# Attention and two mixtures of experts in one kernel: transposes in 64-row halves, the gate of two steps at once, and work moved in three places

## The diff under test

Six things are changed.

- `turn`: each head's 128 x 120 tile is turned in two halves of 64 rows, to two banks (4 for the first halves, 5 for the second), in place of one transpose; `pT` is laid out by half, then head.
- The gate: `xTs` and `lgp` hold two steps. `gate_parts` and `gate_sum` run once in two steps, on 256 columns; `keep_parts` and `take_logits` too. `g_out` counts pairs, and `flip` waits for a pair's logits only in every second step, otherwise for `x_kept`.
- VectorE: the preferences of the first 20 steps (`prefer`) and their hits (`first_hits`) stood ahead of the normalizations of steps 22 and 23; they now stand behind those of steps 21 and 22.
- The slot inputs: the last addition of the block's sum to `acc` is left out. ScalarE copies the block's sum to SBUF, and the slot inputs are two accumulated products, `acc` with `faded * fade` and the block's sum with `faded`.
- The combination: left halves of tiles were combined in the order 0 to 5, (second layer, experts 3 to 7), 6 to 8, (spread), 9 to 11. They are now 0 to 5, (experts 3 and 4), 6 to 8, (experts 5 to 7), 9, (spread), 10 and 11.
- One `twice` tile is added and a gap in SBUF is shortened by it.

```diff
-        pT = [sb(att, f"pT{i}", [P, H, P]) for i in range(2)]
+        pT = [sb(att, f"pT{i}", [P, 2 * H, 64]) for i in range(2)]
-        xTs = [sb(att, f"xTs{i}", [P, DC, P]) for i in range(2)]
-        lgp = [sb(att, f"lgp{i}", [P, P]) for i in range(2)]
+        xTs = [sb(att, f"xTs{i}", [P, DC, 2 * P]) for i in range(2)]
+        lgp = [sb(att, f"lgp{i}", [P, 2 * P]) for i in range(2)]
...
@@ TensorE, turn
                 for i in range(H):
-                    t = nc.tensor.transpose(ps[0:KC, 4 + i // 4, (i % 4) * P:(i % 4) * P + P], sc[n % 3][:, i, :],
-                                            ident[:, :])
+                    for wh in range(2):
+                        q = slice(64 * wh, 64 * wh + 64)
+                        t = nc.tensor.transpose(ps[0:KC, 4 + wh, i * 64:(i + 1) * 64], sc[n % 3][q, i, :], ident[q, q])
                 t.then_inc(s["transposed"], 1)
@@ weigh
-                               lhsT=pT[n % 2][0:KC, i, 64 * wh:64 * wh + 64],
+                               lhsT=pT[n % 2][0:KC, wh * H + i, :],
@@ flip
                 if n > 0:
-                    pe.wait_ge(s["g_out"], n)
+                    pe.wait_ge(s["x_kept"], n)
+                if n > 1:
+                    pe.wait_ge(s["g_out"], n // 2)
@@ gate
-                pe.wait_ge(s["x_kept"], n + 1)
+                pe.wait_ge(s["x_kept"], 2 * m + 2)
                 for c in range(DC):
-                    i = mm(ps[32 * c:32 * c + 32, 7, 0:P], lhsT=wgate[:, c, :], rhs=xTs[n % 2][:, c, :],
+                    i = mm(ps[32 * c:32 * c + 32, 7, 0:2 * P], lhsT=wgate[:, c, :], rhs=xTs[m % 2][:, c, :],
                            start=True, stop=True)
...
-                pe.wait_ge(s["part_kept"], n + 1)
-                mm(ps[:, 7, P:P + E], lhsT=lgp[n % 2][:, :], rhs=sel32[:, 0:E], start=True,
-                   stop=True).then_inc(s["gated"], 1)
+                pe.wait_ge(s["part_kept"], m + 1)
+                for i in range(2):
+                    g = mm(ps[:, 7, 2 * P + i * E:2 * P + (i + 1) * E], lhsT=lgp[m % 2][:, i * P:(i + 1) * P],
+                           rhs=sel32[:, 0:E], start=True, stop=True)
+                g.then_inc(s["gated"], 1)
@@ TensorE's loop over the steps
+                gating = n > 0 and n % 2 == 0
                 if n > NN - 4:
                     weigh(n)
-                    gate_parts(n - 1)
-                    gate_sum(n - 1)
-                else:
-                    if n > 0:
-                        gate_parts(n - 1)
+                if gating:
+                    gate_parts(n // 2 - 1)
+                if n <= NN - 4:
                     weigh(n)
-                    if n > 0:
-                        gate_sum(n - 1)
+                if gating:
+                    gate_sum(n // 2 - 1)
@@ ScalarE's loop
-                if n > 1:
-                    take_logits(n - 2)
+                if n > 2 and n % 2 == 1:
+                    take_logits(n // 2 - 1)
                 keep(n)
...
-                if n > 0:
-                    keep_parts(n - 1)
+                if n > 0 and n % 2 == 0:
+                    keep_parts(n // 2 - 1)
@@ VectorE's loop
                 if n > 0:
                     keep_x(n - 1)
-                if n == NN - 2:
-                    dve.wait_ge(s["g_out"], EARLY)
-                    prefer(0, EARLY, early_go)
-                if n == NN - 1:
-                    early_go(first_hits(0, EARLY))
                 if n + 3 < NN:
                     masks(n + 3, n)
                 norms(n)
+                if n == NN - 3:
+                    dve.wait_ge(s["g_out"], EARLY // 2)
+                    prefer(0, EARLY, early_go)
+                if n == NN - 2:
+                    early_go(first_hits(0, EARLY))
@@ slot inputs: TensorE
-            pe.wait_ge(s["soft_added"], E)
+            pe.wait_ge(s["sum_kept"], 1)
+            pe.wait_ge(s["s_step"], 8)
             for c in range(DC):
-                t = mm(ps[:, 5, c * SLOTS:(c + 1) * SLOTS], lhsT=acc[R, c * P:(c + 1) * P], rhs=faded[R, :],
-                       start=True, stop=True)
+                mm(ps[:, 5, c * SLOTS:(c + 1) * SLOTS], lhsT=acc[R, c * P:(c + 1) * P], rhs=twice[R, :],
+                   start=True, stop=False)
+                t = mm(ps[:, 5, c * SLOTS:(c + 1) * SLOTS], lhsT=hs[R, 1, c * P:(c + 1) * P], rhs=faded[R, :],
+                       start=False, stop=True)
@@ ScalarE
+            act.wait_ge(s["soft_summed"], E)
+            a.copy(hs[R, 1, :], ps[R, 4, :]).then_inc(s["sum_kept"], 1)
@@ VectorE
-            soft_add(E - 1)
             dve.wait_ge(s["s_act"], 1)
             go(w.tensor_scalar(faded[R, :], sel32[R, :], fin[R, 1:2], None, ALU.mult))
             dve.wait_ge(s["soft_step"], 2 * E + 1)
             go(w.tensor_scalar(massed[R, :], faded[R, :], mass[R, 0:1], None, ALU.mult))
+            dve.wait_ge(s["soft_exped"], 2 * E)
+            go(w.tensor_scalar(twice[R, :], faded[R, :], fade[R, 0:1], None, ALU.mult))
@@ the combination: TensorE
             first_halves(0, 6)
-            layer2(1, 3, E)
+            layer2(1, 3, 5)
             first_halves(6, 9)
+            layer2(1, 5, E)
+            first_halves(9, 10)
             spread_slots(1)
-            first_halves(9, HALVED // 2)
+            first_halves(10, HALVED // 2)
@@ ScalarE and VectorE, the copies of the combined tiles
-            halves(0, 0, 6)
+            halves(0, 0, 10)
             keep_slots(1)
-            halves(0, 6)
+            halves(0, 10)
...
-            halves(0, 1, 9)
+            halves(0, 1, 11)
             take_spread(1)
-            halves(0, 9)
+            halves(0, 11)
```

More of the change, by code:

```diff
@@ L199, in program @@
         fin = sb(end, "fin", [P, 3])
+        twice = sb(end, "twice", [P, SLOTS])
         dens = sb(end, "dens", [P, SLOTS])
@@ L204, in program @@
         sinT = sb(end, "sinT", [P, DC, SLOTS])
-        _gap = sb(end, "gap", [P, ROUTED // 4 - (4 * DC * F - 4 * TB * DM) // 4 - 464])
+        _gap = sb(end, "gap", [P, ROUTED // 4 - (4 * DC * F - 4 * TB * DM) // 4 - 496])
         w2a = sb(end, "w2a", [P, DC * F])
@@ L235, in program @@
           rows_in0 rows_in1 rows_in2 w1_in w2_in filled drained soft_step tops_step tops_ready soft_exped soft_summed soft_added
-          y_turned y_kept y_scored l_kept l_turned l_out e_turned e_kept
+          y_turned y_kept y_scored l_kept l_turned l_out e_turned e_kept sum_kept
           units_in last1_in lg_out lg_in comb_step comb_shifted s_step s_act s_pe pair_used
@@ L352, in _ @@
                 sp.wait_ge(x_out[i], 16 * (NN // XB))
-            sp.wait_ge(s["g_out"], NN)
+            sp.wait_ge(s["g_out"], NN // 2)
             for u in range(4):
@@ L502, in _ @@
                 means(b)
-            pool.wait_ge(s["g_out"], NN)
+            pool.wait_ge(s["g_out"], NN // 2)
             g.memset(acc[:, :], 0.0)
@@ L640, in join_windows, with gate_parts, gate_sum @@
                    ).then_inc(s["vsum_done"], 1)
-            def gate_parts(n):
-                if n == 0:
+            def gate_parts(m):
+                if m == 0:
                     pe.wait_ge(s["wgate_in"], 16)
-                pe.wait_ge(s["x_kept"], n + 1)
+                pe.wait_ge(s["x_kept"], 2 * m + 2)
                 for c in range(DC):
-                    i = mm(ps[32 * c:32 * c + 32, 7, 0:P], lhsT=wgate[:, c, :], rhs=xTs[n % 2][:, c, :],
+                    i = mm(ps[32 * c:32 * c + 32, 7, 0:2 * P], lhsT=wgate[:, c, :], rhs=xTs[m % 2][:, c, :],
                            start=True, stop=True)
                 i.then_inc(s["part_done"], 1)
-            def gate_sum(n):
-                pe.wait_ge(s["part_kept"], n + 1)
-                mm(ps[:, 7, P:P + E], lhsT=lgp[n % 2][:, :], rhs=sel32[:, 0:E], start=True,
-                   stop=True).then_inc(s["gated"], 1)
+            def gate_sum(m):
+                pe.wait_ge(s["part_kept"], m + 1)
[3 more added lines that the diff above has]
+                g.then_inc(s["gated"], 1)
             score(0)
@@ L687, in _ @@
             flip(NN - 1)
-            gate_parts(NN - 1)
-            gate_sum(NN - 1)
-            pe.wait_ge(s["g_out"], NN)
+            gate_parts(NN // 2 - 1)
+            gate_sum(NN // 2 - 1)
+            pe.wait_ge(s["g_out"], NN // 2)
             pe.wait_ge(s["const_step"], made["all"])
@@ L929, in _ @@
             pe.wait_ge(s["units_in"], 16 * UNITS)
-            pe.wait_ge(s["s_step"], 10)
+            pe.wait_ge(s["s_step"], 11)
             def hidden(pair):
@@ L1039, in keep, with keep_parts, take_logits @@
                     act.wait_ge(s["pv_done"], n - 1)
-                a.copy(pT[n % 2][0:KC, :, :], ps[0:KC, 4:6, :].rearrange("p a (b c) -> p (a b) c", c=P)
+                a.copy(pT[n % 2][0:KC, :, :], ps[0:KC, 4:6, :].rearrange("p a (b c) -> p (a b) c", c=64)
                        ).then_inc(s["pT_ready"], 1)
-            def keep_parts(n):
-                act.wait_ge(s["part_done"], n + 1)
-                if n > 1:
```

(22 more changed lines are left out.)

## What the kernel has to compute

```python
# attention: 4 batches, 8 heads, 768 positions, 64 wide; block 32, window 16
k_sum = k.reshape(B, H, nb, block, D).max(axis=3)
v_sum = v.reshape(B, H, nb, block, D).mean(axis=3)
scores_all = concat([where(|i - j| < window, scale * q @ k.T, -1e9), scale * q @ k_sum.T + log(block)])
a = exp(scores_all - max); a = a / (sum(a) + 1e-9)
x = a @ concat([v, v_sum])                       # 3072 tokens x 512

# first mixture: every token to one of 8 experts, at most 384 tokens each
logits = x @ w_gate
order = np.argsort(-logits.flatten())
for idx in order:                                # greedy, best logit first
    tok, e = idx // E, idx % E
    if assigned[tok] >= 0 or counts[e] >= cap: continue
    assigned[tok] = e; counts[e] += 1
out[mask_e] = relu(x[mask_e] @ w1[e]) @ w2[e]

# second mixture, soft: 32 slots, 4 an expert
logits = x @ phi
slot_input = softmax_over_tokens(logits).T @ x   # 32 x 512
slot_out[e] = relu(slot_input[e] @ w1[e]) @ w2[e]
return softmax_over_slots(logits) @ slot_out     # 3072 x 512
```

## Baseline

| | |
|---|---|
| median of 3 runs | 657.5 us (657.28 to 658.0) |
| profiled execution: its time | 659.25 us |
| profiled execution: its span | 657.5 us |
| mean granted TensorE clock | 0.956 |
| TensorE matmuls busy | 590.0 us (90%) |
| VectorE busy | 295.8 us (45%) |
| ScalarE busy | 203.1 us (31%) |
| chain that ended last | TensorE 78%, VectorE 10%, ScalarE 4% |

### Profiler output for the unedited kernel

The page is one execution under the profiler, slowest core; times in us unless marked ns, Lnnn a source line. Parts: engine busy times, 40 slices in busy tenths (PEclk is TensorE's granted clock), DMA queues, the critical chain, the costliest instruction groups (busy, mean ns, idle before and its releaser), DMA issues.

```text
span 657.5 us, 12861 instructions
## 1 busy us (share of the span) xinstructions
PE 590.0 (90%) x4750; PEld 337.0 (51%) x4750; DVE 295.8 (45%) x1125; ACT 203.1 (31%) x683; POOL 116.6 (18%) x157
## 2 busy tenths in 40 slices
PE   3899999842399999999999999999999999998993
PEld 2667777631255464455455445546446546544453
DVE  4868687656735524534733633552440220002323
ACT  4978888810111031032022113113103104111113
POOL 5717433010200202202102022020210110102000
PEclk9999999975589999999999999999999999998997
DMA  8976761148522260550343322223043236306998
GB/s 355 413 295 242 253 251 51 66 172 376 191 110 93 84 256 4 177 233 25 144 160 130 128 72 106 108 69 129 18 162 128 67 113 256 121 11 259 384 374 290
DMA packets 22302, 112.97 MB, mean 172 GB/s; under 512 B 2608, under 2 KB 9392, under 8 KB 15600
## 3 DMA queue, kind: packets, MB, share of 16 engines
q1 hardware_dynamic: 16032, 98.97, 38.6%
q0 software_dynamic: 2768, 7.08, 3.8%
q10 hardware_dynamic: 3456, 6.29, 2.5%
HBM read 99.35 MB, written 12.98 MB: 171 GB/s over the span
## 4 chain that ended last, share of the span: by engine, by line
PE 78%; DVE 10%; ACT 4%; issue 3%; DMA 2%; POOL 1%; DVEq 0%; ACTq 0%; SPq 0%; POOLq 0%
PE ps L815 28%; PE ps L847 24%; ACT sc L1031 3%; PE ps L938 2%; DVE hit L1403 2%; PE ps L964 2%; PE ps L612 2%; PE ps L583 2%; PE ps L593 2%; PE ps L705 2%; PE ps L749 1%; PE ps L756 1%; PE ps L622 1%; PE ps L977 1%; PE ps L632 1%
## 5 line engine op out<-in xcount | busy, mean ns | idle before, releaser
L815 PE MATMUL ps<-xT,w1s 128*128 128x384 f32 x512 | 192.1, 509 | 0.0
L847 PE MATMUL ps<-w2s,hT 128*128 128x512 f32 x384 | 174.7, 600 | 0.0
L815 PEld LDWEIGHTS ps<-xT,w1s 128*128 128x128 f32 x512 | 90.7, 192 | 47.3 <-issue 5.4
L847 PEld LDWEIGHTS ps<-w2s,hT 128*128 128x128 f32 x384 | 69.8, 190 | 71.5 <-issue 69.2
L1089 ACT ACTIVATE hT<-ps 128x384 f32<-128x384 f32 x92 | 43.6, 489 | 158.9 <-PE ps L815 146.6
L1031 ACT ACTIVATE sc<-sc,nmax 128x120 f32<-128x120 f32 x192 | 73.6, 390 | 3.2 <-DVE nmax L1236 3.2
L520 POOL DMA_INDIRECT xg<-x_rows,idx x24 | 29.1, 1211 | 199.5 <-DVE idx L1371 166.2
L1089 ACT ACTIVATE yb<-ps 128x512 f32<-128x512 f32 x24 | 14.3, 597 | 123.0 <-PE ps L847 123.0
L1236 DVE CUSTOM_DVE_ANT_0 sc<-ps,mask 128x120 f32<-128x120 f32 x192 | 41.3, 273 | 8.7 <-PE ps L583 5.8
L1403 DVE TENSOR_TENSOR hit<-rm,piv 128x768 bf16<-128x768 f32 (+1 forms) x35 | 39.1, 1119 | 1.2
L1089 ACT ACTIVATE xT<-ps 128x384 f32<-128x384 f32 (+2 forms) x32 | 14.1, 490 | 78.4 <-PE ps L749 41.2
(11 more groups left out here) (247 smaller groups left out, 676.5 us busy)
## 6 DMA issues: line engine op xcount, KB each, us to landing
w1s<-w SPq DMA_DIRECT2D x8, 2048.0 KB, 7.5
w2s<-w SPq DMA_DIRECT2D x8, 2048.0 KB, 7.5
units<-v SPq DMA_DIRECT2D x7, 2048.0 KB, 11.8
units<-v SPq DMA_DIRECT2D x10, 1024.0 KB, 10.5
vwin<-vw SPq DMA_DIRECT2D x8, 1024.0 KB, 12.8
x_rows<-xo ACTq DMA_DIRECT2D x24, 256.0 KB, 4.0
vwin<-vw SPq DMA_DIRECT2D x2, 2048.0 KB, 12.3
out<-units SPq DMA_DIRECT2D x16, 256.0 KB, 3.3
```

What stands on the lines that cost most here:

```text
L815: i = mm(ps[:, 2 + fc % 2, 0:CAP], lhsT=w1s[:, c, fc * P:(fc + 1) * P], rhs=xT[:, c, :], start=c == 0, stop=c == DC - 1)
L847: i = mm(ps[:, 4 + j, :], lhsT=hT[:, fc, j * P:(j + 1) * P], rhs=w2s[:, fc, :], start=fc == 0, stop=fc == FC - 1)
```

## A guess before measuring

The prediction took TensorE as full in the attention steps, with ScalarE close behind at 4.6 of 4.9 us. Gains of 5 + 3.5 + 0.2 + 1 = 9.7 us gave 648 us, range 642 to 654.

## Timing with the edit

About level: a run takes 0.37% less time than it did.

The kernel after takes 656.45 us (median of 12 runs, 654.07 to 658.62) against 657.8 us for the kernel before on the same chips (656.68 to 660.28). The ratio is 0.9963, with a 95% interval of 0.9947 to 0.998: faster, by 0.37%, which is 2.4 us of this kernel. The two medians themselves are 1.35 us apart; the ratio fits the last nine of the twelve runs of the kernel before, whose median is 658.88 us. Forecast were 9.7 us. The profiled execution spans 655.4 us, 2.1 less than before.

What follows compares the result with a forecast made beforehand.

Steps and rivals of the forecast that it cites:

- TensorE is full, so what it gives up shortens the step: Attention steps: TensorE gives up 0.3 to 0.5 us each, ScalarE then ends the step; 0.25 us over 20 steps, 5 us.
- The halves of the transposes take 0.6 to 0.8 us: Turning in each attention step: sixteen 64-column transposes take 0.6 to 0.8 us, against 1.1 for eight with 128 columns.
- The gate costs 0.2 us a step less: Attention steps: the gate's parts for two steps cost about what one costs now, saving 0.2 us a step.
- Preferences and hits out of the way, 3.2 us, and 0.3 us of waiting: Attention's tail: both fill VectorE's idle time behind normalizations, 3.2 us; transposes no longer wait for a gate copy, 0.3 more.
- The addition left out gives 0.2 us: Slot inputs: an addition of some 0.6 us goes, four matmuls of about 0.2 come; 0.2 us is left.
- Tiles combined earlier are stored earlier, 1 us: End of the kernel: tiles combined earlier start their stores earlier, an estimated gain of 1 us.

## Review

### Why the prediction was right about the sign and wrong about the size

The main cause of the measured outcome, 2.4 us (ratio 0.9963) where 9.7 were forecast: 21 attention steps, for which 5 us were forecast, took 101.74 us before and 101.70 after, because a ring of waits through VectorE, 4.35 us long, sets two in three of them, and because the doubled gate lengthened the six others by more than the halves of the transposes had saved there (0.44 us against 0.26 in a step that joins the windows' sums, 0.37 against nothing in one that sums the windows).

What gain there is shows in the traces at the end of the attention, 1.7 us: 1.1 since the early hits no longer stand ahead of the last normalization, and 0.65 since the last turning of x no longer waits for a copy of logits. The repeated runs don't part the gain so clearly. With the early preferences and hits alone put back the kernel took 657.94 us, 0.9993 of the kernel before (0.997 to 1.0017); with whole heads turned again it took 658.2 us, 1.0014 (0.9995 to 1.0033). Each of the two takes the gain away, so they don't add up, and the first interval overlaps the 0.9947 to 0.998 of the whole change.

**"TensorE is full, so what it gives up shortens the step": the step that failed.** The forecast gave 0.25 us a step for this over 20 steps. It put the limit of all steps at TensorE, from an average over 30 us, and ScalarE next at 4.6 us of 4.9. The average mixed three kinds of steps. Two in three were plain and already took 4.35 to 4.63 us, at or below the "limit" of ScalarE. Their floor is a ring of scores, eight maxima, normalization and turning of x, 4.35 us, in which neither the transposes of the exponentials nor the gate stands. After the change all undisturbed plain steps stand at 4.35 to 4.38, and TensorE, which was relieved of 8 us between 30 and 120 us, waits 8.9 us for the normalization. A store of zeros on VectorE in that ring, 0.27 us long, made plain steps 0.21 us longer and left the other kinds alone, which shows that VectorE's work stands in the ring; that it closes through TensorE's scores and turning of x is read from the chain. The same work of TensorE in another order, scores ahead of the turning of x, took 662.74 us: it put the gate into the ring and made two steps 9.17 us long for 8.7, so no run has yet taken the ring away.

**"The halves of the transposes take 0.6 to 0.8 us": right.** Sixteen take 0.61 us, for 0.92 to 1.04 before. But they pay only in a step that TensorE sets. With the halves alone the steps that join the windows' sums fell from 5.17 to 4.91 us, and those that sum the windows did not move from 6.85: there, in the chain, the next turning of x waits for ScalarE, which copies the sums and then the logits. That kernel as a whole took 659.76 us, 1.002 of the one before (0.9997 to 1.0043).

**"The gate costs 0.2 us a step less": right on the average, wrong in its place.** All steps with window work are even, and the doubled gate is worked in even steps. There TensorE does 0.64 + 0.54 us of gate for 0.43 + 0.32 before. Join steps went from 4.91 (halves alone) to 5.35 us, windows steps from 6.85 to 7.22; the odd steps, relieved of all gate work, were held by the ring and gave nothing. With the gate in the odd steps instead, join steps take 4.58 and windows steps 6.8 to 6.9 us, and the kernel is at 0.9944 (0.9915 to 0.9972). Freed of the gate, windows steps then waited for loads and copies of keys and values, 1.2 to 1.3 us at a time. Over the stretch the whole change thus has: 1.7 us won in plain steps, most of them at 4.5 to 4.6 before, and 1.3 in one that had held a pause, against 0.55 lost in three join steps, 1.2 in three windows steps, and 1.28 in one step with a pause of TensorE.

**"Preferences and hits out of the way, 3.2 us, and 0.3 us of waiting": half of the 3.5.** From the last block of scores to the first product with the hits it took 22.34 us and now 20.63, 1.7 less. The 1.67 us of preferences had cost nothing: they ended at 131.88 us, but the weighted sum that waits for the normalization behind them began at 134.07, when ScalarE's copy of the turned exponentials was there. Only the hits were in the way: the last weighted sum ended at 135.22 us and its normalization began at 136.34, 1.1 us later, for 0.1 us now. With both put back the last normalization came 0.8 us later behind the last block of scores. The wait for the logits' copy was worth 0.65 us, twice the forecast: the last turning of x began 0.70 us behind its normalization, and now 0.05. That the preferences alone were free is read from the trace, not tried by itself.

**"The addition left out gives 0.2 us": 0.05.** From the last score of the slots' logits to the slots' first layer it took 7.59 us before (595.09 to 602.68), and 7.54 after.

**"Tiles combined earlier are stored earlier, 1 us": nothing.** Neither this nor the addition was tried by itself; both are read from the traces. From the slots' first layer to the end it took 54.8 us before, 55.0 after, and 55.0 in the kernel with the halves alone, which has the old order. The last stores fill the DMA engines to the end (share 0.93 over the last 13.5 us before, 0.95 over the last 11.6 after), so only their start counts. It hangs on the second layer for the right halves, and tiles 6 to 8, 1.1 us, were put ahead of the last part of that. The first of these stores was issued 42.9 us after the slots' first layer began, and now 43.4 after. In between, from 640 to 643.8 us, the DMA engines were busy for 0.43 of the time.

**Also missed:** 0.45 us of the 2.67 won by then were lost before the first expert. The second of its three gathers of rows landed 4.78 us after its issue (170.68 us), hardly ahead of the third, so that eight transposes in place of four stood behind the last landing, 1.97 us for 1.12.

**Left open.** Why the clock fell when it did (below), and the difference between the 0.9963 of the change and the 1.0014 with whole heads turned again: 0.5%, some 3 us, with intervals that do not overlap, while stretch and end of the attention differ by 0.8 us in the traces and the spans not at all (655.1 against 655.4). The medians, 658.2 and 656.45, were set against different runs of the kernel before. The halves may thus be worth more than these single traces show.

### What to carry to other kernels

Here a mean busy share near 100% did not make TensorE the limit of every step. Write down the distance from step to step, sort the steps by kind, and find in each kind the ring of waits that closes on itself; here a saving outside of that ring turned into idle time. When work of two steps is lumped into one, see what else stands in that step: here the pair's gate fell on just the steps that TensorE did set. In the last stage, which DMA fills to the end, ask first what the start of the last stores waits for. And before the difference of two traces is put down to a change, see whether it arises behind the first instruction that was changed: here 0.92 of the 2.1 us arose ahead of it.

### What the runs showed of the hardware

**The clock at the end of the attention.** TensorE's granted clock fell from full, 2.4 GHz, to half, 1.2 GHz, at quite different places: by the shares of the windows view at about 138.6 us in the kernel before, 139.6 after, 141.3 with whole heads turned again, 136.6 with the gate in the odd steps, 133.6 with the preferences put back and 128.2 with the halves alone, while the engine's work there was nearly the same. At half clock a weighted sum took 1.97 us for 1.15, and the last turning of x with the two gate stages behind it 3.30 us for 1.97. The early fall goes with the 1.8 us that the halves alone lost behind the last scores. From 124 to 128 us TensorE was busy for 2.96 of 4 us there, for 3.04 in the kernel before and for 2.42 in the kernel after, which kept their clock for another ten us and more: the busy time just ahead doesn't tell which falls.

**Pauses inside a stream of matmuls.** In the kernel after TensorE stopped for 0.96 us at 71.2 us in the middle of one weighted sum, with no wait on a semaphore between its matmuls; with the halves alone for 1.87 us, up to 71.44 us, after the first of 32 score matmuls. In both, a transfer of 16 KB on an instruction queue ran shortly before: from 69.70 to 70.63 us and from 69.03 to 69.96 us. The kernel before had one such pause, of 0.84 us up to 41.12 us, behind a transfer from 38.72 to 39.82 us. But in the kernel after 16 such transfers ran between 20 and 120 us, and TensorE paused twice (the other pause took 0.35 us). The Trainium skill ("Runtime: NRT & Kernel Launch", Instruction fetch mechanics) says that instructions are fetched in blocks of 16 KiB and that the cost is "mostly hidden". The size agrees with this case's transfers (16384 bytes), and so does it that most of them had no pause behind them; that these transfers caused the pauses is not shown by any run here.
